# A chunk's keys turned by VectorE and 16 transfers instead of by TensorE

### What is the reference?

```python
for t in range(S):                                   # alpha, k, q, v: (B, H, S, D)
    state = alpha[:, :, t, :, None] * state + einsum('bhd,bhe->bhde', k[:, :, t], v[:, :, t])
    y[:, :, t] = einsum('bhd,bhde->bhe', q[:, :, t], state)
x = y.transpose(0, 2, 1, 3).reshape(B, S, H * D)     # 384 wide
h = maximum(x @ w_in, 0)                             # 384 -> 1024
conv = conv over 3 tokens of h, by conv_w
x = (h * sigmoid(conv)) @ w_out                      # 1024 -> 384
xn = (x - mean(x)) / sqrt(var(x) + 1e-6) * g_ln
out = x + maximum(xn @ w_ch1, 0) @ w_ch2             # 384 -> 1536 -> 384
```

### Which lines change?

In chunks 6 and later that have an update, k_hat is turned by VectorE in 32x32 blocks into the decay tile of the chunk, and SyncE puts the blocks in place in k_row with 16 transfers. TensorE's four transposes into a PSUM bank and ScalarE's copy from there are left out for these chunks. The step out (and upd, state, x) of the second and third chunk of a window stands one MLP tile later. The next step a that writes this decay tile waits for the transfers.

```diff
@@ -141,20 +141,19 @@
         def inverses(n):
             return [("inv", (n, i)) for i in range(NI)]
 
-        beside = {("gate", LAG - 1): [("kt", A)],
-                  ("proj", FT1 - LAG): [("a", Bc)],
+        beside = {("proj", FT1 - LAG): [("a", Bc)],
                   ("proj", FT1 - 2): [("sc", A)],
                   ("cx", CT - 1): [("out", A), ("upd", A)] + inverses(Bc)[:2],
                   ("z", 0): [("state", A), ("x", A)],
                   ("z", 1): inverses(Bc)[2:],
                   ("z", 2): [("qk", Bc)],
                   ("proj2", 1): [("a", Cc)],
-                  ("proj2", 2): [("sc", Bc), ("kt", Bc)] + inverses(Cc),
-                  ("proj2", 3): [("out", Bc), ("upd", Bc), ("state", Bc), ("x", Bc)],
+                  ("proj2", 2): [("sc", Bc)] + inverses(Cc),
+                  ("proj2", 4): [("out", Bc), ("upd", Bc), ("state", Bc), ("x", Bc)],
                   ("z", 6): [("qk", Cc)],
                   ("proj2", 5): [("a", An)],
-                  ("proj2", 6): [("sc", Cc), ("kt", Cc)] + inverses(An),
-                  ("proj2", 7): [("out", Cc), ("upd", Cc), ("state", Cc), ("x", Cc)],
+                  ("proj2", 6): [("sc", Cc)] + inverses(An),
+                  ("proj2", 8): [("out", Cc), ("upd", Cc), ("state", Cc), ("x", Cc)],
                   ("z", 11): [("qk", An)]}
         if g == 0:
             beside = {("gate", 2): inverses(A)[:1], ("gate", 3): inverses(A)[1:2],
@@ -169,9 +168,8 @@
                       ("proj2", 5): [("out", Bc), ("upd", Bc), ("state", Bc), ("x", Bc)],
                       ("z", 9): [("qk", Cc)],
                       ("proj2", 7): [("a", An)],
-                      ("proj2", 8): [("sc", Cc), ("kt", Cc)] + inverses(An),
-                      ("proj2", 10): [("out", Cc), ("upd", Cc), ("state", Cc), ("x", Cc)],
-                      ("proj2", 11): [("qk", An)]}
+                      ("proj2", 8): [("sc", Cc)] + inverses(An),
+                      ("proj2", 11): [("out", Cc), ("upd", Cc), ("state", Cc), ("x", Cc), ("qk", An)]}
         plan = []
         for item in mlp:
             plan.append(item)
@@ -326,6 +324,8 @@
 
         krow_turned = sem("krow_turned")
         krow_copied = sem("krow_copied")
+        keys_turned = sem("keys_turned")
+        krow_moved = sem("krow_moved")
         u_done = sem("u_done")
         ends_done = sem("ends_done")
         state_sum = sem("state_sum")
@@ -369,6 +369,16 @@
 
         def updates_before(n):
             return (n // NCH) * NUP + n % NCH
+
+        KT_EARLY = updates_before(EARLY)
+
+        def copies_before(n):
+
+            return min(updates_before(n), KT_EARLY)
+
+        def moves_before(n):
+
+            return 16 * NQ * NQ * max(updates_before(n) - KT_EARLY, 0)
 
         def sums_through(n):
 
@@ -442,6 +452,17 @@
                 u = n % NCH
                 sp.dma_start(values(n)[:, :, 0:D],
                              v[n // NCH:n // NCH + 1, :, u * P:(u + 1) * P, :].rearrange("b h s d -> s (b h) d")).then_inc(v_loaded[a_slot(n)], 16)
+
+            def move_keys(n):
+
+                if n >= EARLY and has_update(n):
+                    sp.wait_ge(keys_turned, updates_before(n) - KT_EARLY + 1)
+                    sp.wait_ge(u_done, updates_before(n))
+                    for i in range(NQ):
+                        for j in range(NQ):
+                            held = decay[n % 2][j * Q:(j + 1) * Q, :].rearrange("t (p c) -> t p c", p=NP)[:, :, i * Q:(i + 1) * Q]
+                            to = k_row[i * Q:(i + 1) * Q, :].rearrange("t (p c) -> t p c", p=NP)[:, :, j * Q:(j + 1) * Q]
+                            sp.dma_start(to, held).then_inc(krow_moved, 16)
 
             def move_rows(g):
 
@@ -474,6 +495,7 @@
                 if n + 1 < NCHUNK:
                     load_decays(n + 1)
                 load_values(n)
+                move_keys(n)
                 if n % (NCH // NW) == (AHEAD + 2) % (NCH // NW):
                     move_rows((n - AHEAD - 2) // (NCH // NW))
                 if n + 1 < NCHUNK:
@@ -563,7 +585,7 @@
                             act.wait_ge(scores_done, 2 * n + i + 1)
                             nc.scalar.activation(sc[:, i, :], banks(n)[1 + i][:, :], ACT.Copy).then_inc(scores_copied, 1)
                     elif what == "kt":
-                        if has_update(n):
+                        if n < EARLY and has_update(n):
                             act.wait_ge(krow_turned, updates_before(n) + 1)
                             nc.scalar.activation(k_row[:, :], banks(n)[0][:, :], ACT.Copy).then_inc(krow_copied, 1)
                     elif what == "x":
@@ -665,6 +687,7 @@
 
                         if n >= 2:
                             dve.wait_ge(hats_done, n - 1)
+                            dve.wait_ge(krow_moved, moves_before(n - 1))
                         if n < EARLY:
                             dve.wait_ge(a_turned, n + 1)
                             steps = banks(n)[0]
@@ -689,7 +712,10 @@
                         if i == 0:
                             dve.wait_ge(decay_done, u + 1)
                             before = u - 2 if u <= AHEAD + 1 else u - 1
-                            if before >= 0 and has_update(before):
+                            if before >= EARLY:
+                                dve.wait_ge(scores_done, 2 * before + 2)
+                                dve.wait_ge(keys_turned, updates_before(before + 1) - KT_EARLY)
+                            elif before >= 0 and has_update(before):
 
                                 dve.wait_ge(krow_turned, updates_before(before) + 1)
                             elif before >= 0:
@@ -719,6 +745,10 @@
                             dve.wait_ge(k_split, n - EARLY + 1)
                             nc.vector.scalar_tensor_tensor(out=k_hat(n)[:, :], in0=keys[:, :], scalar=own_keys[:, :], in1=k_hat(n)[:, :],
                                                            op0=ALU.mult, op1=ALU.mult).then_inc(hats_done, 1)
+                            if has_update(n):
+
+                                dve.wait_ge(hats_done, n + 1)
+                                nc.vector.transpose(keys[:, :], k_hat(n)[:, :]).then_inc(keys_turned, 1)
                     elif what == "state":
                         if has_update(n):
                             new_state(n)
@@ -840,13 +870,10 @@
                             ins.then_inc(scores_done, 1)
 
             def turn_keys(g, n):
-                if has_update(n):
+                if n < EARLY and has_update(n):
 
                     pe.wait_ge(hats_done, n + 1)
-                    if n >= EARLY:
-                        pe.wait_ge(decay_done, EARLY)
-                        pe.wait_ge(krow_copied, updates_before(n))
-                    elif n == AHEAD + 1:
+                    if n == AHEAD + 1:
 
                         pe.wait_ge(centred, CT * (F2 // CW))
                     for p in range(NP):
@@ -892,7 +919,8 @@
                 if has_update(n):
 
                     ps_g = banks(n)[2]
-                    pe.wait_ge(krow_copied, updates_before(n) + 1)
+                    pe.wait_ge(krow_copied, copies_before(n + 1))
+                    pe.wait_ge(krow_moved, moves_before(n + 1))
                     for p in range(NP):
                         for i in range(2):
                             r = slice(i * HP, (i + 1) * HP)
```

### What did one profiled run look like?

The page is one execution under the profiler, slowest core; times in us unless marked ns, Lnnn a source line. Parts: engine busy times, 40 slices in busy tenths (PEclk is TensorE's granted clock), DMA queues, the critical chain, the costliest instruction groups (busy, mean ns, idle before and its releaser), DMA issues.

```text
span 648.5 us, 12754 instructions
## 1 busy us (share of the span) xinstructions
PE 627.7 (97%) x5077; PEld 600.4 (93%) x5077; DVE 519.2 (80%) x965; ACT 228.6 (35%) x452; POOL 82.6 (13%) x111
## 2 busy tenths in 40 slices
PE   6898999889999999999999999999999999999998
PEld 6787899789999999999999999999999999999897
DVE  6989866988988899779988899779997899239513
ACT  1555443244322542234322443215422343215310
POOL 1750244200001000010001000010000100010001
PEclk8999999989999999999999999999999999999999
DMA  8970035230262212630153202640135201110021
GB/s 219 308 208 11 2 73 112 73 98 4 54 146 65 65 38 37 160 99 1 43 107 98 86 15 47 154 116 2 38 59 150 85 2 23 29 37 1 6 32 37
DMA packets 123237, 47.65 MB, mean 73 GB/s; under 512 B 86799, under 2 KB 122410, under 8 KB 123178
## 3 DMA queue, kind: packets, MB, share of 16 engines
q1 hardware_dynamic: 113696, 34.23, 23.7%
q10 hardware_dynamic: 9482, 12.60, 5.5%
HBM read 37.37 MB, written 4.72 MB: 65 GB/s over the span
## 4 chain that ended last, share of the span: by engine, by line
PE 78%; DVE 15%; issue 3%; ACT 2%; DMA 1%; SPq 0%; ACTq 0%; DVEq 0%
PE bank L959 8%; PE bank L965 8%; PE bank L960 8%; PE bank L993 7%; PE bank L989 7%; PE bank L988 7%; DVE cv L737 4%; PE bank L939 4%; PE bank L838 4%; PE bank L944 4%; PE bank L940 3%; PE bank L869 3%; PE bank L918 3%; PE bank L920 3%; PE bank L919 3%
## 5 line engine op out<-in xcount | busy, mean ns | idle before, releaser
L604 ACT ACTIVATE g_hi<-bank 128x384 fp32r<-128x384 f32 x96 | 47.5, 495 | 171.5 <-PE bank L965 171.5
L959 PE MATMUL bank<-x_hi,w_ch_hi 128*128 128x384 f32 x288 | 100.1, 348 | 1.3 <-ACT x_hi L596 1.3
L960 PE MATMUL bank<-x_hi,w_ch_lo 128*128 128x384 f32 x288 | 96.4, 335 | 0.0
L772 DVE SCALAR_TENSOR_TENSOR g_lo<-bank,g_hi 128x384 fp32r<-128x384 f32 x96 | 52.0, 542 | 54.1 <-ACT g_hi L604 53.5
L737 DVE SCALAR_TENSOR_TENSOR cv<-h,small_t,cv 128x384 f32<-128x384 f32 x128 | 78.2, 615 | 21.0 <-ACT cv L588 14.0
L988 PE MATMUL bank<-w_ch_hi,g_hi 128*128 128x384 f32 x264 | 88.4, 335 | 0.0
L989 PE MATMUL bank<-w_ch_lo,g_hi 128*128 128x384 f32 x264 | 88.2, 334 | 0.0
L523 POOL TENSOR_SCALAR_AFFINE_SELECT sc<-sc 128x512 f32<-128x512 f32 x48 | 30.9, 667 | 372.7 <-ACT sc L564 372.7
L698 DVE RECIPROCAL k_main<-decay 128x128 f32<-128x128 f32 x88 | 75.4, 910 | 2.4 <-PE bank L838 1.4
L939 PE MATMUL bank<-g_hi,w_out_hi 128*128 128x384 f32 x192 | 66.9, 348 | 3.1 <-DVE g_hi L748 2.6
L918 PE MATMUL bank<-xt_hi,w_in_hi 128*128 128x386 f32 x192 | 66.0, 344 | 2.1 <-ACT h L582 2.1
(11 more groups left out here) (116 smaller groups left out, 1133.1 us busy)
## 6 DMA issues: line engine op xcount, KB each, us to landing
a_in<-in_alpha_dram SPq DMA_DIRECT2D x72, 96.0 KB, 2.3
q_in<-in_q_dram SPq DMA_DIRECT2D x72, 96.0 KB, 2.5
k_in<-in_k_dram SPq DMA_DIRECT2D x72, 96.0 KB, 2.4
loaded<-in_moe_w_ch_dram ACTq DMA_DIRECT2D x12, 384.0 KB, 5.9
scratch<-scratch SPq DMA_DIRECT2D x128, 36.0 KB, 2.0
out_dram<-scratch ACTq DMA_DIRECT2D x24, 192.0 KB, 2.5
v_in<-in_v_dram SPq DMA_DIRECT2D x22, 192.0 KB, 2.8
loaded<-in_moe_w_in_dram ACTq DMA_DIRECT2D x6, 256.0 KB, 5.7
```

The lines of the kernel that those rows point to most:

```text
L959: pe.matmul(dst, hi[:, wcols], x2_hi[:, c, :], start=c == 0, stop=False)
L960: pe.matmul(dst, lo[:, wcols], x2_hi[:, c, :], start=False, stop=False)
```

### What were the times without the change?

| | before |
|---|---|
| time, median of 3 runs | 649.16 us (648.29 to 649.67) |
| the profiled execution | 650.28 us, span 648.5 us |
| TensorE busy | 627.7 us (97%) |
| VectorE busy | 519.2 us (80%) |
| ScalarE busy | 228.6 us (35%) |
| GpSimd busy | 82.6 us (13%) |
| chain that ended last | PE 78%, DVE 15%, issue 3% |
| DMA, mean | 73 GB/s, 123237 packets |
| transfers between SBUF tiles (move_rows) | 128 of 36 KB, 2.0 us from issue to landing |

### What was predicted before the run?

TensorE was taken to set the time from the second window on, with no slack for transfers on SyncE's queue: 649 - 12 + 42 + 6 + 3 = 688 us, range 666 to 706.

### What happened to the run time?

Change in run time: +10.7%.

The changed kernel takes 717.47 us (median of 4 runs, 715.68 to 721.0), the kernel before 648.83 us (648.29 to 649.67) on the same chip: a ratio of 1.107, 95% interval 1.104 to 1.109. It is 69 us slower; 39 us slower was forecast, and the time lies outside the stated range of 666 to 706 us.

A forecast was written before the change was run, and what follows sets the result against it.

The forecast's parts named there:

- 51 us for the queue (42, 6 and 3): SyncE's queue: 42 us in three windows whose second chunk has an update, 6 us in the first window, 3 us third chunks elsewhere.
- 12 us won on TensorE: TensorE, fifteen chunks: each loses four turns of its keys, priced at 0.8 us, all on the path.
- it is time on the queue: SyncE's one queue, program order: 10.4 us for keys, 10.4 for rows, so third chunk's loads start 15.5 us later.
- slack for its extra turn: VectorE: gains one more turn of 1.09 us per chunk and has slack for it.
- +42 us for three windows: Three windows whose second chunk has an update: late q stops VectorE and then TensorE, about 14 us each.
- the 14 that had been said: TensorE's stall behind late q in each such window: about 14 us, after one or two us of slack.
- +3 us for third chunks elsewhere, "just fit": Third chunks outside the three windows: their transfers just fit on the queue, together +3 us.
- The forecast of 6 us for window 0: First window: 16 transfers begin near its end and their 10.4 us don't fit before the update, estimated +6 us.

### Why the direction was right and the size wrong

A window is 384 tokens of the MLPs, with the steps of three chunks of the attention between its tiles; in windows 1, 3 and 5 the second of these chunks has an update, and so keys to turn and send.

**The main cause: one in-order queue.** The 69 us are the changed kernel's 717.5 us against 648.8. Leaving the 240 transfers out, but keeping SyncE's waits for the turned keys and the update before them, gave 681.4 us; leaving these waits out as well gave 662.6 us; putting the outputs back at their old places besides gave 651.3 us. In this order of taking away, 36.1 us are the transfers on the queue, 18.8 us the queue standing still for the turned keys, together 55 of 69 us; 11.3 us are the later outputs, 2.7 us the rest (651.3 against 648.6). The parts are not independent: each is what its removal gave with the ones above it gone. The kernel before took 648.8 us beside the changed kernel, 647.6 beside the run without transfers and 648.6 beside the other two, so the first two parts are good to about 1 us. The forecast was 39 us: 51 us for the queue (42, 6 and 3) less 12 us won on TensorE. The queue's 51 us came out near, as 55; of the 30 us missed, some 15 are the gain that didn't come (2.7 us lost instead of 12 won), 11 are the later outputs, which had no term, and 4 the queue.

**Right: the mechanism, and where it acts.** It was said that the keys of a window's second chunk go out ahead of the window's rows and of the third chunk's loads, that 16 transfers take 10.4 us to issue, and that VectorE, which works in order, stands still for q and TensorE with it, in three windows. The trace has exactly this: 16 transfers of keys took 10.24 us, 0.64 apart, q's loads left 21.4 us after the keys were turned, VectorE stood 16.87 us and TensorE 11.15 us in window 3 (12.3 and 11.7 in windows 1 and 5). With the keys of these three second chunks turned by TensorE again, a fifth of the transfers, the kernel took 677.8 us (one run). The Trainium skill, in "DMA: Bandwidth & Descriptors", section "Issuing engines are not separate DMA queues", calls the sequencer's time to initiate a DMA "usually small relative to the DMA itself". The trace differs: here one transfer of 16 KB takes 0.64 us to issue and lands 1.8 us after its issue, so for 16 of them issue is 10.2 of some 12 us.

**Right: it is time on the queue.** With rows and loads ahead of the keys the kernel took 717.2 us; TensorE's wait was then 12.6 us for the keys' transfers instead of 11.2 us behind q. The order keys, loads, rows was not run, so that no order helps is not shown.

**Wrong, the step that failed first: 12 us won on TensorE.** Four turns were priced at 0.8 us from one place of the trace, ahead of the first proj of a window. Part of that 0.8 us was a wait for VectorE's g_hi which the turns stood in front of: VectorE wrote it until 366.85 us, and the matmul behind the turns began at 366.90 (the kernel before, timeline of VectorE):

```profile
366.49 0.36 DVE L748 CAST g_hi<-cv 128x384 fp32r<-128x384 f32 x1
```

At a second chunk, without such a wait, the turns cost 0.4 us (from the scores to the next tile 1.51 us with them, 1.10 without); taken to hold for the third chunks too, that is nine chunks. Where the first chunk's turns stood, TensorE, without them, reached the gate tile earlier and waited 0.7 us for it; the turns there had been free. And VectorE's extra turn at the end of each window (0.71 us; 1.09 had been allowed) stands ahead of the next window's first tiles, where TensorE waited another 0.3 to 1.0 us for the copies of h (the row tiles were done 3.8 to 4.5 us after the start of the last step in windows 1 to 5, against 3.1 in the kernel before; in windows 6 and 7, which have no such turn at their end, 2.0 us in both). Turns of nine chunks at 0.4 us are 3.6 us, and the run with only these two things of the change left was 2.7 us slower than before (651.3 against 648.6), not 12 faster. It was said that VectorE has slack for its extra turn; it is busy 80% of the span, but at the seam of two windows it has none, since it still works off the next chunk's keys and the three row tiles there.

**Wrong in size: +42 us for three windows.** Windows 1, 3 and 5 grew by 22.4, 17.7 and 19.2 us net; against the run with neither transfers nor waits, which has the later outputs too, by 15.1, 16.0 and 18.5, so 50 us. In window 3 the account against the kernel before is: 11.15 us behind q, less than the 14 that had been said (VectorE stood 16.9 us, and TensorE could run on for over 5 of them, not one or two); 2.21 us for the second chunk's own keys, which were not in the sum; 1.0 us in two waits at its head; 0.8 us less for two turns of 0.4; and two stretches at half clock. Of those, the sum had nothing. The granted clock (stretches of window 3 of the changed kernel: PE, PEld, DVE, ACT and POOL busy, PEclk, DMA):

```profile
380.00:384.00 4.00, 0.00 (x0) 0.00 (x0) 3.07 (x4) 0.00 (x0) 0.00 (x0) 0.50 0.73 199
384.00:388.00 4.00, 1.12 (x10) 1.15 (x12) 3.93 (x7) 0.00 (x0) 0.00 (x0) 0.50 0.33 58
388.00:391.00 3.00, 3.00 (x17) 2.78 (x15) 2.93 (x8) 1.08 (x2) 1.22 (x2) 0.50 0.14 23
391.00:395.00 4.00, 4.00 (x22) 4.00 (x21) 3.44 (x5) 0.49 (x1) 0.00 (x0) 0.88 0.17 27
```

It falls to 0.50, so to 1.2 GHz, while TensorE stands, and stays there for some 5 us of work after the stall (386.9 to 392), which is 2.5 us at the full rate's price; another 3.4 us at half clock follow the 2.21 us wait, 1.7 us. The sum, 11.15 + 2.2 + 1.0 - 0.8 + 2.5 + 1.7 = 17.8 us, meets the 17.7 us of the window. But what the clock takes was not to be had back: with 45 idle matmuls in each of the three stalls the time at half clock was 34 instead of 65 us, and the kernel took 724.4 us instead of 717.5; TensorE came to the next wait earlier. So the slow stretches are part of how the windows' time reads, and are not shown to be a cause.

**Wrong: +3 us for third chunks elsewhere, "just fit".** The keys of the third chunk in windows 2 and 4 made TensorE wait 2.9 and 0.9 us, in window 4 it stood another 2.2 us ahead of the third chunk's scores, after VectorE had waited 3.7 us for q and 1.9 us for k, and windows 2 and 4 grew by 4.9 and 5.3 us; without the transfers they were 1.3 us over before each. The wait for the second chunk's keys themselves was taken for zero and is 2.7, 2.2 and 3.0 us in windows 1, 3 and 5.

**Missing: the later outputs.** No term was given to them. With transfers and queue waits gone they cost 11.3 us, 7.9 of it between the ends of windows 0 and 1 (86.8 against 78.9 us). In window 0 the third chunk's outputs, its update and the next chunk's q and k all stand behind the last tile, and VectorE reaches the row tiles later; TensorE waits 4.2 us for a tile's low part and 4.7 us for the next window's h, where it had waited 0.2 and 2.1 us (and 1.2 us for a mask ahead of them). In that run the granted clock then reads 0.50 for 13.6 us, against 3.4 us in the run with the outputs at their old places, so a part of the 11.3 us is work at half clock in the tiles behind these waits. The forecast of 6 us for window 0 gave about the right size by luck: it was put down to transfers that don't fit, and the waits are there without them.

### What carries over to other kernels?

When transfers are added to a queue, lay out what already goes through it in the stage, with the issue time of each, and ask of every entry behind the new ones when its data is needed: here 16 small transfers at 0.64 us each, and their wait at the queue's head, held up loads that VectorE had already waited 0.56 us for. Price an instruction that is to go from two places, one of them with no wait behind it; the distance to the next one can hold a wait that the instruction only covers. And when leaving something out to price it, look whether its waits are left in: here they alone were 19 us.

### What did the runs show that was not expected?

- Issue of a transfer between SBUF tiles takes nearly the same for 16 KB (0.64 us, 16 in 10.24) as for 36 KB (0.65 to 0.70 us, 16 in 10.43 to 11.26), while a load of q or k from HBM took 0.43 to 0.8 us (4 in 1.74 to 3.19). A smaller transfer saved nothing on the queue.
- VectorE's 32x32 turn of a 128x512 tile takes 0.71 us when the result is written in the order of the blocks, and 1.09 us in the form that also reorders them (L696, L736, L744).
- After a wait of only 2.2 to 3.0 us the granted clock went to 0.50 for 3.4 us in several windows, and with the stalls of 11 to 12 us for 10.2 to 13.7 us, which began within the stall.
